# Dividing GpSimd's long instructions in a fused attention and MLP kernel

**Profiler page.** The page is one execution under the profiler, slowest core; times in us unless marked ns, Lnnn a source line. Parts: engine busy times, 40 slices in busy tenths (PEclk is TensorE's granted clock), DMA queues, the critical chain, the costliest instruction groups (busy, mean ns, idle before and its releaser), DMA issues.

```text
span 804.5 us, 15368 instructions
## 1 busy us (share of the span) xinstructions
PE 793.7 (99%) x5339; PEld 729.8 (91%) x5339; DVE 640.2 (80%) x1215; ACT 489.1 (61%) x897; POOL 407.5 (51%) x362
## 2 busy tenths in 40 slices
PE   8999999999999999999999999999999999999998
PEld 7999999999988989988999999888999999999997
DVE  7989999989988886666666689997777887878666
ACT  4888888889987876665655678767432222222221
POOL 3143443265578965725444456954494763919000
PEclk9999999999999999999999999999999999999999
DMA  6755475465441102000200200200200202100102
GB/s 159 171 153 135 109 172 127 112 171 122 102 111 46 37 2 79 27 1 27 79 1 27 79 1 28 81 26 2 66 27 2 79 1 64 29 27 27 45 32 83
DMA packets 67491, 53.65 MB, mean 67 GB/s; under 512 B 30432, under 2 KB 55456, under 8 KB 67424
## 3 DMA queue, kind: packets, MB, share of 16 engines
q1 hardware_dynamic: 66320, 52.16, 24.8%
q10 hardware_dynamic: 1104, 0.62, 0.3%
HBM read 27.30 MB, written 3.15 MB: 38 GB/s over the span
## 4 chain that ended last, share of the span: by engine, by line
PE 90%; DVE 4%; ACT 2%; issue 2%; DVEq 0%; ACTq 0%
PE ps L950 34%; PE ps L978 15%; PE ps L992 12%; PE ps L773 8%; PE ps L756 8%; PE ps L723 5%; PE ps L726 4%; PE ps L819 1%; PE ps L820 1%; PE ps L740 1%; DVE gl L2026 1%; PE ps L796 1%; DVE tl L2054 0%; DVE hid L2021 0%; DVE sq L2065 0%
## 5 line engine op out<-in xcount | busy, mean ns | idle before, releaser
L950 PE MATMUL ps<-th,wh 128*128 128x256 f32 x840 | 238.8, 284 | 2.2 <-DVE pair L1957 1.6
L950 PE MATMUL ps<-tl,wh 128*128 128x256 f32 x840 | 237.7, 283 | 0.0
L950 PE MATMUL ps<-th,wl 128*128 128x256 f32 x840 | 237.7, 283 | 0.0
L950 PEld LDWEIGHTS ps<-th,wh 128*128 128x128 f32 x840 | 161.0, 192 | 5.5 <-DVE pair L1957 1.8
L950 PEld LDWEIGHTS ps<-tl,wh 128*128 128x128 f32 x840 | 161.0, 192 | 1.9
L950 PEld LDWEIGHTS ps<-th,wl 128*128 128x128 f32 x840 | 161.0, 192 | 0.0
L2527 POOL TENSOR_TENSOR wl<-wraw,wh 128x448 fp32r<-128x448 f32 x80 | 106.3, 1355 | 1.3
L1816 DVE TENSOR_SCALAR_CACHE_REDUCE sf<-ps 128x768 f32<-128x768 f32 x96 | 91.3, 953 | 13.9 <-PE ps L726 11.7
L1825 DVE TENSOR_TENSOR ptl<-ps,pth 128x512 fp32r<-128x512 f32 x144 | 94.8, 683 | 5.1 <-ACT pth L1199 4.7
L1199 ACT ACTIVATE pth<-ps 128x512 fp32r<-128x512 f32 x144 | 83.0, 591 | 24.2 <-PE ps L773 17.4
L1209 ACT ACTIVATE pbuf<-sf,minn 128x768 f32<-128x768 f32 x96 | 89.1, 930 | 2.7 <-DVE sf L1816 1.4
(11 more groups left out here) (165 smaller groups left out, 1778.6 us busy)
## 6 DMA issues: line engine op xcount, KB each, us to landing
k<-atile SPq DMA_DIRECT2D x30, 192.0 KB, 3.2
q<-atile SPq DMA_DIRECT2D x28, 192.0 KB, 3.4
o1raw<-in_moe_w_out SPq DMA_DIRECT2D x8, 512.0 KB, 3.7
vnat<-in_v SPq DMA_DIRECT2D x16, 192.0 KB, 3.2
wraw<-in_moe_w_in SPq DMA_DIRECT2D x24, 128.0 KB, 2.4
moved<-osb SPq DMA_DIRECT2D x16, 192.0 KB, 3.8
wraw<-in_moe_w_val SPq DMA_DIRECT2D x24, 128.0 KB, 2.7
o2raw<-in_moe_w_out SPq DMA_DIRECT2D x12, 256.0 KB, 3.0
```

What stands on the lines that cost most here:

```text
L950: last = pe.matmul(dst[:, 0:HC], a[w][:, j, kt, :], b[c][:, j, kt, :], start=(opened and kt == 0 and i == 0), stop=(kt == KH - 1 and i == ...
```

**Timings so far.**

- time, median of 3 runs: 807.66 us (807.52 to 808.34)
- the profiled execution, its own time: 806.25 us
- its span in the profile: 804.5 us
- TensorE matmul busy: 793.7 us, 99%
- VectorE busy: 640.2 us, 80%
- ScalarE busy: 489.1 us, 61%
- GpSimd busy: 407.5 us, 51%, 362 instructions
- granted TensorE clock: full speed in all 40 slices
- chain that ended last: TensorE 90%, VectorE 4%, ScalarE 2%, issue 2%

**Reference program.**

```python
# attention: batch 2, 8 heads, 768 tokens, head size 64; 16 clusters
scores = np.where(mask, scale * q @ k.T, -1e9); attn = softmax(scores); x = attn @ v   # -> 1536 x 512
# first MLP: w_in 512 x 2048, w_out 2048 x 512
h = x @ w_in
g = np.where(h >= 1, h, np.where(h <= -1, 0.0, (h + 1) ** 2 / 4))
x = g @ w_out
# second MLP: w_gate, w_val 512 x 1536, w_out 1536 x 512
xn = x / np.sqrt(np.mean(x * x, -1) + 1e-6) * rms_g
g = xn @ w_gate
out = (g / (1 + np.exp(-g)) * (xn @ w_val)) @ w_out
```

**Modification.** The high part of a weight pair (1,792 columns) is made by four instructions instead of one, its low part by eight of 224 columns instead of four of 448. The low part of an output-weight block (512 columns) and each token sum (2 x 256 columns) are made in two halves. The order of the work on GpSimd stays, and the counts that others wait for are scaled.

```diff
-        PIECES = 4
+        PIECES = 8
+        HIGH_PIECES = 4
 
         def out_pieces(q):
-            return 2 * q if q < NP1 else 2 * NP1 + q - NP1
+            return 4 * q if q < NP1 else 4 * NP1 + 2 * (q - NP1)
...
             def high_up(q):
                 s = q % 3
                 pool.wait_ge(up_summed, 4 * q + 4)
-                pool.tensor_scalar(wh[s][:, :, :, :], wraw[s][:, :, :, :], 1.0, 0.0, ALU.mult, ALU.add).then_inc(up_high, 1)
+                cols = WE // HIGH_PIECES
+                hi, raw = (x[s][:, :, :, :].rearrange("p j k m -> p (j k m)") for x in (wh, wraw))
+                for i in range(HIGH_PIECES):
+                    o = slice(i * cols, (i + 1) * cols)
+                    pool.tensor_scalar(hi[:, o], raw[:, o], 1.0, 0.0, ALU.mult, ALU.add).then_inc(up_high, 1)
 
             def low_up(q, first, count):
                 s = q % 3
                 cols = WE // PIECES
                 hi, lo, raw = (x[s][:, :, :, :].rearrange("p j k m -> p (j k m)") for x in (wh, wl, wraw))
-                pool.wait_ge(up_high, q + 1)
-                for i in range(first, first + count):
+                pool.wait_ge(up_high, HIGH_PIECES * (q + 1))
+                for i in range(2 * first, 2 * (first + count)):
                     o = slice(i * cols, (i + 1) * cols)
                     pool.tensor_tensor(lo[:, o], raw[:, o], hi[:, o].bitcast(F32), ALU.subtract).then_inc(up_split, 1)
...
             def low_out(q, e):
                 pool.wait_ge(out_high, q + 1)
                 if q < NP1:
                     i = q % 2
-                    pool.tensor_tensor(o1l[i][:, e, :], o1raw[i][:, e, :], o1h[i][:, e, :].bitcast(F32), ALU.subtract)\
-                        .then_inc(out_split, 1)
+                    for o in (slice(0, DM // 2), slice(DM // 2, DM)):
+                        pool.tensor_tensor(o1l[i][:, e, o], o1raw[i][:, e, o], o1h[i][:, e, o].bitcast(F32), ALU.subtract)\
+                            .then_inc(out_split, 1)
                 else:
                     i = (q - NP1) % NO2
-                    pool.tensor_tensor(o2l[i][:, :], o2raw[i][:, :], o2h[i][:, :].bitcast(F32), ALU.subtract).then_inc(out_split, 1)
+                    for o in (slice(0, DM // 2), slice(DM // 2, DM)):
+                        pool.tensor_tensor(o2l[i][:, o], o2raw[i][:, o], o2h[i][:, o].bitcast(F32), ALU.subtract)\
+                            .then_inc(out_split, 1)
...
+            def in_halves(out, minuend, subtrahend):
+                for k in range(KH):
+                    pool.tensor_tensor(out[:, k], minuend[:, k], subtrahend[:, k], ALU.subtract).then_inc(t_sums, 1)
...
-                    pool.tensor_tensor(t[:, 1], part(c, 1, 1), part(c, 0, 1), ALU.subtract).then_inc(t_sums, 1)
+                    in_halves(t[:, 1], part(c, 1, 1), part(c, 0, 1))
                 elif k == 1:
-                    pool.tensor_tensor(t[:, 2], part(c, 0, 1), part(c, 0, 0), ALU.subtract).then_inc(t_sums, 1)
+                    in_halves(t[:, 2], part(c, 0, 1), part(c, 0, 0))
                 elif k == 2:
-                    pool.wait_ge(t_sums, 4 * TURN[prep] + 2)
-                    pool.tensor_tensor(t[:, 3], part(c, 1, 1), t[:, 2], ALU.subtract).then_inc(t_sums, 1)
+                    pool.wait_ge(t_sums, 8 * TURN[prep] + 4)
+                    in_halves(t[:, 3], part(c, 1, 1), t[:, 2])
                 else:
-                    pool.wait_ge(t_sums, 4 * TURN[prep] + 3)
-                    pool.tensor_tensor(t[:, 5], part(c, 1, 0), t[:, 3], ALU.subtract).then_inc(t_sums, 1)
+                    pool.wait_ge(t_sums, 8 * TURN[prep] + 6)
+                    in_halves(t[:, 5], part(c, 1, 0), t[:, 3])
```

More of the change, by code:

```diff
@@ L1276, in first_t @@
                     if j in T_SUM:
-                        act.wait_ge(t_sums, T_SUM[j])
+                        act.wait_ge(t_sums, 2 * T_SUM[j])
                     else:
@@ L1386, in t_hi @@
                     if j in T_SUM:
-                        act.wait_ge(t_sums, 4 * TURN[prep] + T_SUM[j])
+                        act.wait_ge(t_sums, 8 * TURN[prep] + 2 * T_SUM[j])
                     elif prep < 3:
@@ L2052, in t_lo @@
                     if j in (2, 3):
-                        dve.wait_ge(t_sums, 4 * TURN[prep] + j + 1)
+                        dve.wait_ge(t_sums, 8 * TURN[prep] + 2 * j + 2)
                     dve.tensor_tensor(tl[c][:, j], t_source(c, j), th[c][:, j].bitcast(F32), ALU.subtract).then_inc(t_low, 1)
@@ L2531, in fill_up @@
                 high_up(q)
-                low_up(q, 0, PIECES)
+                low_up(q, 0, PIECES // 2)
             def high_out(q):
@@ L2607, in early @@
                 if fixed == 3:
-                    low_up(0, 0, PIECES)
+                    low_up(0, 0, PIECES // 2)
                 if fixed == NH - 6:
@@ L2646, in values_and_output @@
                         if fixed == NH - 2:
-                            pool.wait_ge(up_high, 2)
+                            pool.wait_ge(up_high, 2 * HIGH_PIECES)
                         elif fixed is None or fixed + 1 < NH:
@@ L2652, in values_and_output @@
                         else:
-                            pool.wait_ge(out_split, 4)
+                            pool.wait_ge(out_split, 8)
                         pool.wait_ge(output_half_moved[1 - u], filled(n - 1, 1 - u, 1))
```

**Forecast.** TensorE was taken to bound the kernel nearly everywhere, with GpSimd preparing weight pairs under deadlines. Sum: 807.7 + 4.6 (idle at pairs 12, 19) + 1.5 (contention) + 0.5 (pairs 10, 14) - 1.6 (VectorE) = 812.7 us, range 809.0 to 816.5.

**Outcome.** Change in run time: +1.5%.

| | before | changed |
|---|---|---|
| time, median of 5 runs | 808.19 us (807.52 to 808.34) | 819.48 us (817.03 to 820.14) |
| ratio to before, 95% interval | | 1.0149 [1.0137, 1.0161] |
| profiled execution, its own time | 806.25 us | 820.14 us |
| its span | 804.5 us | 818.3 us |
| TensorE busy / not busy | 793.7 / 10.8 us | 800.9 / 17.4 us |

What follows compares the result with a forecast made beforehand.

Steps and rivals of the forecast that it cites:

- A fixed cost of about 0.19 us per GpSimd instruction: GpSimd's weight-pair preparation: each added instruction costs 0.19 us whatever its size, 14 over two pairs in a row 2.7 us.
- 0.4 us of margin at pairs 12 and 19: Low parts end 0.4 us before TensorE opens these pairs; 2.7 us less that gives 2.3 us idle each, +4.6 us.
- 1.5 us of contention: Added GpSimd instructions before pairs 12 and 19 also lose time to VectorE: 28 x 0.1 = 2.8 us, 1.5 taken.
- Pairs 10 and 14: 0.5 us: Smaller margins of the same kind at these two weight pairs, with 0.5 us allowed for them.
- an idle microsecond costs a microsecond: TensorE's new idle time before pairs 12 and 19, 2.3 us each, entered the sum as +4.6 us, nothing further.
- VectorE waits less, 1.6 us come back: Shorter GpSimd instructions cut VectorE's waits; of TensorE's 2.57 us idle between 500 and 600 us, 1.6 is given back.
- The way to the other side: GpSimd's preparations end no later and the 2.57 us return whole: 805.1 us; faster by over 0.2% given 0.07.

**Why the prediction came out in direction but not in size.**

The main cause of the loss: the change divides GpSimd's preparation of weight pairs that were ready just in time, so TensorE stands idle for 7.8 us before four pairs (2.8, 2.2, 0.4 and 2.4 us before pairs 10, 12, 14 and 19), and after the three long ones its granted clock falls to the 1.2 GHz level, so that the next steps take 7.78, 6.77 and 6.75 us instead of 5.03, another 6.2 us. The measured loss is 11.3 us between the medians, 13.8 between the profiled spans. I forecast 812.7 us, 5.0 more than before, and it took 819.48, outside the range of 809.0 to 816.5.

Point by point:

- *A fixed cost of about 0.19 us per GpSimd instruction, 2.7 us for the 14 added ones before pair 12's deadline.* Right. From the first sum of pair 11 to the last low piece of pair 12 GpSimd took 21.38 us before (574.38 to 595.76) and 24.28 after (579.09 to 603.37): 2.90 us more, 0.21 per instruction, VectorE's share included. For pairs 18 and 19 it was 3.06 us more.
- *0.4 us of margin at pairs 12 and 19, so some 2.3 us of idle time each, and 1.5 us of contention on both.* Right for the idle time: 2.2 and 2.4 us; the 1.5 us of contention did not come on top. With just these pairs (and 11 and 18) left whole in the changed kernel the loss fell from 1.49% to 0.49%; with just pairs 11 and 12 divided in the kernel before it took 0.31% more.
- *Pairs 10 and 14: 0.5 us.* Mis-sized. Pair 10 alone waited 2.8 us. A sum of the same kind would have given about the allowance: in the kernel before, pair 10's low part ended 2.9 us ahead of its use (527.40 against 530.32 us), and 18 added instructions at 0.19 us are 3.4 us, so 0.5 us of idle time. The stretch grew by 4.0 us, and it also began 1.5 us later, since TensorE ran 1.2 us later where it frees the buffer for the load; and TensorE was at pair 10 no later than before, because it waited less for VectorE just ahead of it. So the microseconds that I gave back for VectorE were spent again at this deadline. That two terms of a sum meet at one deadline was not in the forecast.
- *The step that failed: that an idle microsecond costs a microsecond.* The sum had no term for the clock. With 20 throw-away matmuls before each of the three waits, GpSimd was just as late, but the clock stayed at 1.00 and the kernel took 814.73 us (ratio 1.0091 instead of 1.0149). By the ratios 4.7 us of the 11.3 are the clock's, by the medians 3.5; in the profiled execution, the slowest, the three slow steps are 6.2 us, of which some 0.7 come with any stop. The forecast's range would have held the kernel with the matmuls.
- *VectorE waits less, 1.6 us come back.* About right: TensorE's waits for VectorE in the MLPs went from 2.6 to 1.4 us. VectorE's busy time fell by 14 us, from 640.2 to 626.0, and nearly all of that lay off the path. The longest VectorE subtraction of two SBUF tiles between 494 and 546 us took 1.85 us before and 1.21 after, 0.68 undisturbed. The page "SBUF — State Buffer" of the Trainium skill, section "Who interferes with whom", says that a VectorE instruction with two SBUF inputs contends with a GpSimd instruction that reads SBUF, and it calls the port pair that the two share an exclusive lock. Read as a wait of up to one whole GpSimd instruction, this makes VectorE's waits shorter where GpSimd's instructions are, and the trace agrees.
- *The way to the other side, both engines taking turns so much better that nothing is late.* It did not happen: GpSimd's stretches up to pairs 12 and 19 grew by about 3 us each, the one up to pair 10 by 4.

The loss is no property of dividing as such. Divided only at pairs that had margin (2 to 8 and 15 to 17), with the token sums and output weights in halves, the kernel took 805.81 us, 0.9979 [0.9966, 0.9991] of the kernel before, with 118 of the 188 added instructions. And the parts do not add: high parts alone cost 0.08%, low parts alone 0.25%, both together 1.33%, since a margin that hides most of one is spent once.

The page "TensorE: Matmul & The Clock Gate" of the Trainium skill, section "What's actually happening", says of the clock that "the default state is throttled, and activity releases the throttle". The rows agree: while TensorE had no matmuls, from 530.3 to 533.1 us, the granted clock went from 1.00 to 0.50, and it returned to 1.00 at 538.8 us, with matmuls running.

Open: why the clock falls after a given wait in some cases and not in others. A wait of 2.17 us at pair 12 of the changed kernel cost the clock; one of 2.23 us at the same pair did not, with high and low parts divided and the halves left out. With pairs 11 and 12 alone divided, two runs of seven had a lower mean clock (0.998); but so had, with 0.996 or 0.997, 5 of 22 runs of the kernel before beside them, which has no wait of that length, and no trace shows where they lost it.

**What to carry to other kernels.**

Before dividing or lengthening the work of an engine that is "half idle", look for the places where its result is ready just in time (end of its last instruction against the start of the user), and charge every added instruction there; with 0.4 us of margin, 14 instructions of 0.2 us are a stall, elsewhere they are free. A wait that the change removes just ahead of such a place brings the user forward and eats the margin. Where TensorE comes to wait two microseconds or more, allow for a second term for the matmuls at the lower clock, here 1.5 to 2.8 us per wait where the clock fell, and not after each such wait; if the wait can't be avoided, throw-away matmuls in it kept the clock here. Test parts of a change together as well as alone, since margins hide each part alone.

**What the runs showed of the hardware that was not expected.**

- With waits of 2.2 to 2.8 us without matmuls the granted clock fell from 1.00 to 0.50 (1.2 GHz), and the next 42 matmuls took 6.57 to 7.78 us instead of 5.03. After 6.2 us without matmuls they took 7.71 us, so no longer.
- The fall can come when the matmuls are already running again: idle to 756.16 us, clock 1.00 to about 757.3, then 0.50.
- It is not certain: after a wait of 2.23 us the clock stayed at 1.00 and the step took 5.26 us, and of seven runs with one wait (2.8 us in the trace) two had a mean clock of 0.998 (811.15 and 811.30 us), five 0.999 or 1.000 (809.11 to 810.02 us).
- Waits of 0.4 and 1.05 us left the clock at 1.00, and the step behind them took 5.26 or 5.27 us instead of 5.03.
- A GpSimd instruction over 448 columns cut in two takes about 0.2 us longer in all; the low pieces went from 80 x 1,355 ns to 160 x 790 ns.
